# Second expert's w2 gathers between the write and the read back of the third routing's values

### Which function is being tuned?

```python
scores = scale * np.matmul(q, k.transpose(0, 1, 3, 2)) - np.log(S)   # q, k, v: 4 x 12 x 448 x 64
attn = 1.0 / (1.0 + np.exp(-scores))
x = np.matmul(attn, v)                        # as 1792 tokens x 768

# _moe_ref: N = 1792, D = 768, E = 8, F = 1024, cap = N // E
flat = (x @ w_gate).flatten()
for idx in np.argsort(-flat):                 # best (token, expert) value first
    tok, e = int(idx) // E, int(idx) % E
    if assigned[tok] >= 0 or counts[e] >= cap:
        continue
    assigned[tok] = e
    counts[e] += 1
for e in range(E):
    mask = assigned == e
    out[mask] = np.maximum(x[mask] @ w1[e], 0.0) @ w2[e]

# _moe2_ref: d_ff = 2048
h = x @ w_in
g = np.maximum(h, 0.0) + alpha * np.minimum(h, 0.0)
return g @ w_out
```

### What does the change do?

The write of the third routing's values (r = 2) and their read back are two functions now. For r = 2 the write stands where both stood, then come six of the eight w2 gathers of the second expert, then the read back, then the last two gathers (their slots, of units 14 and 15, come free during the second expert's w1 products). For the other routings both stay together. The sixth to eighth pass of routing 2 move from steps 26, 29, 30 to 29, 30, 31, and what follows them moves one step: threshold 33, flags 34, index 36, selection from 40.

```diff
@@ -400,7 +400,7 @@
                 if r == 2:
-                    passes, later = (21, 22, 23, 24, 25, 26, 29, 30), (32, 33, 35, 39)
+                    passes, later = (21, 22, 23, 24, 25, 29, 30, 31), (33, 34, 36, 40)
                 elif r == 3:
                     passes, later = range(43, 51), (53, 54, 56, STEPS + 4)
@@ -534,21 +534,33 @@
+            def store_suit(r):
+                wait(suit_done, r + 1)
+                pool.dma_start(suit_flat[r % 2].rearrange("e (p g) -> p e g", g=G), suit[:]).then_inc(suit_stored, 16)
+
+            def spread_suit(r):
+                wait(suit_stored, 16 * (r - 1))
+                pool.dma_start(rank_in[:], suit_flat[r % 2].unsqueeze(1).to_broadcast([E, DIGIT, P * G])
+                               ).then_inc(rank_loaded, 16)
+
             def repeat_suit(r):
-
-                wait(suit_done, r + 1)
-                flat = suit_flat[r % 2]
-                pool.dma_start(flat.rearrange("e (p g) -> p e g", g=G), suit[:]).then_inc(suit_stored, 16)
-                wait(suit_stored, 16 * (r - 1))
-                pool.dma_start(rank_in[:], flat.unsqueeze(1).to_broadcast([E, DIGIT, P * G])).then_inc(rank_loaded, 16)
-
+                store_suit(r)
+                spread_suit(r)
+
+            SPARE = w2_unit(1, EC) - UNIT_RING - OWN
+            assert 0 <= SPARE < EC
             for r in range(2):
                 gather_w1(r, range(WIDE_SLOT))
                 gather_x(r)
                 gather_w1(r, range(WIDE_SLOT, DC))
                 if r == 1:
-                    repeat_suit(2)
-                gather_w2(r)
+                    store_suit(2)
+
+                gather_w2(r, range(EC - SPARE))
+                if r == 1:
+                    spread_suit(2)
+                gather_w2(r, range(EC - SPARE, EC))
             for q in range(GROUPS):
```

### What did one profiled run look like?

The page is one execution under the profiler, slowest core; times in us unless marked ns, Lnnn a source line. Parts: engine busy times, 40 slices in busy tenths (PEclk is TensorE's granted clock), DMA queues, the critical chain, the costliest instruction groups (busy, mean ns, idle before and its releaser), DMA issues.

```text
span 1085.3 us, 16532 instructions
## 1 busy us (share of the span) xinstructions
PE 983.5 (91%) x6336; PEld 863.2 (80%) x6336; DVE 589.3 (54%) x1452; ACT 390.7 (36%) x628; POOL 188.3 (17%) x202
## 2 busy tenths in 40 slices
PE   5999999805978799899989999999999999999994
PEld 3666656505968689789988999999899999989993
DVE  3444444487748555974975396397629737211110
ACT  4676766401033212335422223551222356122212
POOL 0010110004250010234501003450100335100001
PEclk9999999955988899999999999999999999999998
DMA  9789897215368576757796954669696536966501
GB/s 208 223 255 262 253 267 226 114 54 198 97 189 308 197 224 172 253 196 199 222 358 209 240 194 126 185 200 373 204 250 221 154 115 193 358 237 219 187 1 51
DMA packets 121476, 222.32 MB, mean 205 GB/s; under 512 B 51424, under 2 KB 69216, under 8 KB 121408
## 3 DMA queue, kind: packets, MB, share of 16 engines
q1 hardware_dynamic: 88064, 120.34, 35.6%
q0 software_dynamic: 21280, 91.59, 27.0%
q10 hardware_dynamic: 12064, 9.47, 3.0%
HBM read 184.84 MB, written 36.52 MB: 204 GB/s over the span
## 4 chain that ended last, share of the span: by engine, by line
PE 76%; DVE 14%; ACT 3%; issue 2%; DMA 2%; POOL 1%; SPq 0%; ACTq 0%; DVEq 0%; POOLq 0%
PE psum L841 17%; PE psum L853 17%; PE psum L818 9%; PE psum L788 9%; PE psum L612 7%; PE psum L597 6%; DVE hits L1308 6%; PE psum L783 2%; PE psum L581 2%; PE psum L813 1%; PE psum L629 1%; PE psum L622 1%; DVE g_low L1232 1%; DMA raw<-in_moe_w_dram,w_idx 1%; DVE below L1227 1%
## 5 line engine op out<-in xcount | busy, mean ns | idle before, releaser
L841 PE MATMUL psum<-y_high,unit 128*128 128x448 f32 x768 | 233.0, 371 | 9.1 <-DVE y_low L1221 4.5
L853 PE MATMUL psum<-g_high,unit 128*128 128x448 f32 x768 | 231.3, 369 | 6.7 <-DVE g_low L1232 6.7
L841 PEld LDWEIGHTS psum<-y_high,unit 128*128 128x128 f32 x768 | 145.8, 190 | 22.9 <-ACT below L987 5.8
L853 PEld LDWEIGHTS psum<-g_high,unit 128*128 128x128 f32 x768 | 144.3, 188 | 21.5 <-DVE g_low L1232 10.0
L841 PE MATMUL psum<-y_low,unit 128*128 128x448 f32 x384 | 141.4, 368 | 0.0
L853 PE MATMUL psum<-g_low,unit 128*128 128x448 f32 x384 | 140.3, 365 | 0.0
L1204 DVE TENSOR_TENSOR unit<-raw,unit 128x768 fp32r<-128x768 f32 (+1 forms) x106 | 109.8, 1060 | 49.7 <-ACT unit L960 49.2
L986 ACT ACTIVATE above<-psum 128x448 f32<-128x448 f32 x64 | 34.9, 545 | 252.1 <-PE psum L841 252.1
L1227 DVE SCALAR_TENSOR_TENSOR below<-below,neg_alpha,above 128x448 f32<-128x448 f32 x64 | 43.8, 684 | 147.3 <-ACT below L987 146.7
L818 PE MATMUL psum<-h_high,unit 128*128 128x224 f32 x672 | 118.0, 279 | 6.3 <-issue 6.3
L788 PE MATMUL psum<-x_high,unit 128*128 128x224 f32 x672 | 118.8, 278 | 2.9 <-DVE unit L1204 2.9
(11 more groups left out here) (156 smaller groups left out, 1310.0 us busy)
## 6 DMA issues: line engine op xcount, KB each, us to landing
unit<-ffn_parts SPq DMA_DIRECT2D x120, 768.0 KB, 6.3
ffn_parts<-pre_parts POOLq DMA_DIRECT2D x24, 768.0 KB, 4.3
ffn_parts<-unit SPq DMA_DIRECT2D x8, 768.0 KB, 5.8
q_in<-in_q_dram SPq DMA_DIRECT2D x24, 224.0 KB, 5.2
k_in<-in_k_dram SPq DMA_DIRECT2D x24, 224.0 KB, 5.9
v_in<-in_v_dram SPq DMA_DIRECT2D x24, 224.0 KB, 5.3
x_rows<-x_tok POOLq DMA_DIRECT2D x8, 672.0 KB, 5.8
rank_in<-suit_flat POOLq DMA_DIRECT2D x6, 896.0 KB, 13.0
```

Source lines behind the costliest of these rows:

```text
L841: last = pe.matmul(psum[:, IN_BANK, 0:PAIR], w, y[:, c, :], start=(c == 0 and i == 0), stop=(c == DC - 1 and i == 2))
L853: last = pe.matmul(psum[:, OUT_BANK + d, 0:PAIR], w, g[:, m % 2, :], start=(m == 0 and i == 0), stop=(m == FC - 1 and i == 2))
```

### What were the times without the change?

| | before |
|---|---|
| three executions | 1086.79, 1088.32, 1088.34 us |
| median | 1088.32 us |
| profiled execution | 1087.04 us, span of the trace 1085.3 us |
| busy TensorE, VectorE, ScalarE, GpSimd | 983.5, 589.3, 390.7, 188.3 us |
| mean granted TensorE clock | 0.961 |
| DMA `rank_in<-suit_flat`, six times | 896 KB each, median 13.0 us from issue to landing |
| DMA `unit<-ffn_parts`, 120 times | 768 KB each, median 6.3 us |

### What was expected?

The prediction took VectorE's six passes before `y_low` to bound the first FFN product; 3.0 us from earlier passes plus 3.2 us from one pass less made 6.2 us, from 1088.32 us before to 1082.1 us, range 1079.0 to 1085.8.

### What happened to the run time?

The kernel now needs 0.61% less time.

The changed kernel takes 1081.82 us in the median (1080.33 to 1083.01), the kernel before 1087.82 us; the ratio is 0.9939, with a 95% interval of 0.9915 to 0.9963. That is 6.0 us less, where 6.2 us were summed and 1082.1 us were predicted. Four executions of each kernel were timed, one more of the kernel before than when the prediction was made (its median was 1088.32 us then).

The account below looks back on a forecast made before the run.

Parts of the forecast that it names:

- What bounds the stretch: Between second expert's w1 and first FFN products: gathers cause TensorE's 4.0 us w2 wait; VectorE's passes its 4.5 us `y_low` wait.
- One pass, 3.2 us: On VectorE before `y_low`: one pass of 3.18 us leaves the run, so the first FFN product comes 3.2 us earlier.
- Passes that begin earlier, 3.0 us: Six gathers ahead of the read back let VectorE's passes begin near 336 us instead of 339, worth 3.0 us.
- The sum 3.0 + 3.2: At the first FFN product: earlier passes and one pass less add to 6.2 us earlier.
- Nothing gives it back: Behind `y_low`: VectorE has time for the moved pass among FFN products, later steps shift whole, no loss.
- The other side: Read back lands near 343 us, passes begin 4 us later, next g held some 2 us: 1091 us; slower by over 0.2%: 0.03.

### Why was the prediction right, and why its sum was not?

The change made the kernel 6.0 us faster (1081.82 against 1087.82 us, ratio 0.9939). The main cause is the one pass of VectorE that no longer stands before `y_low`, the operand without which TensorE can't begin its first FFN product: with the passes moved and the gathers left in their old order the kernel measured 0.9944 of the time before (0.9926 to 0.9962), as fast as with both. With the gathers reordered and the passes left it measured 0.9979 and, once more, 0.9983, some 2.1 us.

The prediction added two gains, 3.0 us from passes that begin earlier and 3.2 us from one pass less. The total came out, but partly by luck: moving the pass, with the one-step shift behind it, was worth all of it by itself, through a gain in TensorE's clock that the prediction had left out, and the earlier start of the passes added nothing on top that can be measured.

- **What bounds the stretch: right.** The prediction said that the wait before w2 hangs on the gathers, that VectorE sets the first FFN product, and that TensorE's earlier end of w2 would give nothing more. TensorE ended w2 6.7 us earlier (the 4.0 us wait before it gone, and 2.7 us less work, since its granted clock was 1.00 where 4.2 us of it had been at 0.50), and its wait for `y_low` went from 4.5 to 5.9 us. The gain reached the first FFN product as 5.33 us, the passes' part.
- **One pass, 3.2 us: right.** Passes follow each other by 3.18 us in both kernels. Moving that pass and nothing else, to just behind `y_low`, gave 0.9963 (0.9947 to 0.9978).
- **Passes that begin earlier, 3.0 us: somewhat too much.** Counted from the second expert's first w1 product they began at 22.91 us instead of 25.08, 2.2 us earlier (1.8 us in a second profile). The read back landed in time, as predicted: VectorE did not wait for it. What the prediction did not see are the last two gathers, now issued behind the read back: ScalarE waited 0.90 and 0.76 us for them, and the first pass stands behind their split. So the first pass came 4.83 us behind the end of the w1 products (7.12 us in the kernel before), where in all five profiles of this order in which ScalarE did not wait for these gathers, with the first pass at the same step, it came at 3.08 us.
- **The sum 3.0 + 3.2: the step that failed, though the total was right.** The two terms don't add. Each was priced as VectorE's time, and the price of TensorE's idle time was left out, which is in its clock. In the kernel before, the first FFN unit (18 products) came behind a wait of 4.5 us and took 6.6 us at a granted clock of 0.56. With the passes alone the wait was 1.6 us, the clock 1.00, and the unit took 4.0 us: the 3.2 us became over 5. With the gathers as well, TensorE is done sooner, waits 5.9 us, and the unit takes 6.0 us at 0.61: the 2.2 us of earlier passes were paid for with 2.1 us of clock. 2.2 + 3.2 us of VectorE, 0.6 us of clock and 0.9 us further on make 6.8 us in the profiles up to the 15th g; the passes alone have 6.1 us there.
- **The clock is the cause of the slow unit.** With 45 unneeded products in the 5.9 us wait, the same unit took 3.85 us at 1.00. The kernel's time did not show the 2 us (0.9948 of before, beside 0.9940 of the changed kernel on the same chip), in part because these products ran 0.8 us too long. The Trainium skill says, in "TensorE: Matmul & The Clock Gate", "What's actually happening", that the array's clock is gated down when TensorE has been idle, to 1.2 GHz of its 2.4 GHz. The traces agree: 0.50 over the first 4.2 us of w2 behind waits of 3.4 to 4.5 us, 0.56 to 0.72 over FFN units behind waits of 4.1 to 7.3 us, and 1.00 over them behind waits of up to 1.6 us.
- **Nothing gives it back: right, with a little on top.** The prediction let all later work on VectorE shift by one step and expected no loss. With the threshold one step later, a 0.8 us wait of TensorE for the flags that follow it is gone, and the stretch from the first g to the 15th took 107.4 us instead of 108.3. In all four profiles with the threshold at its old step this wait of 0.7 to 0.8 us was there.
- **The other side did not come.** The prediction's way to a slower kernel was a read back that lands too late. That is a real danger all the same: in a kernel with one pass more behind `y_low` (0.9883 of before), the read back, put behind all eight gathers and issued 7.8 us later, made VectorE wait 4.64 us for it, and the kernel measured 0.9947.

What the gathers' order can give is seen where VectorE is out of the way. With the fifth pass also behind `y_low`, in 6.15 us of idle time of VectorE, the kernel takes 0.9883 (0.9863 to 0.9904) of the time before, 1075.14 us against 1088.99. The same passes with the old order of gathers take 0.9936: there VectorE waits 2.50 us for `y_high`, and TensorE is the later. So the order is worth 5.8 us there (on two chips, each ratio good to 0.002), some 2.1 us with the old passes, and nothing measurable with those of the change. A second pass there costs about 3 us (0.9913, with an interval that just touches that of 0.9883), since TensorE then waits 3.0 us for the first g.

Left open: the profiles of the reordered gathers alone show 3.4 and 5.4 us less up to the 15th g, and the timed runs 2.1 us by the ratios, 2.4 and 3.3 us by the medians. Behind the 15th g these two profiles took 613.7 and 612.7 us against 611.1 us of before, but such tails spread from 610.4 to 613.7 us over all the kernels here, so whether something there gives part of the gain back was not shown.

### What carries over to other kernels?

Where an engine waits for the later of two chains, price both before adding gains: one part of a change may be worth nothing, or 5.8 us, depending on where the other stands. Work that nothing needs soon belongs just behind the result that another engine waits for, as far as idle time lies there and no further (one pass gained, a second cost about 3 us). On TensorE a wait can cost more than its length (4.5 us of waiting, and 2.7 us in the products behind it): look at the granted clock of the products behind it.

### What was not expected of the hardware?

- Behind waits of 4.1 to 7.3 us the 18 products of the first FFN unit took 5.3 to 6.6 us, behind waits of up to 1.6 us 3.8 to 4.0 us. So the clock cost up to 2.7 us, more than half of the 4.5 us wait that went before. It isn't in proportion to the wait: 5.3 us behind 4.1, 6.6 us behind 4.5, 5.3 and 5.9 us behind 7.3 us.
- A gather's descriptors took GpSimd 0.94 to 1.0 us, but 1.9 to 2.0 us in some that ran while VectorE was splitting w1 units (`unit<-raw,unit`), in both kernels: three of eight before, two of the first six after (and its last one took 1.8 us). The Trainium skill has, in "GPSIMD Engine Reference", "1. Specifications", that GpSimd's SBUF interfaces are shared with VectorE, with contention from instructions of two SBUF inputs. The split is one of these, and the rows agree in part: all the slow gathers ran beside splits, but two others beside splits took only 0.95 and 1.00 us (315.18 and 322.05 us in the changed kernel). That the splits are the cause was not tested.
- These slow gathers move the read back. It was issued 2.9 to 3.0 us after the first w1 product in profiles with one gather of 1.9 to 2.0 us ahead of it, 4.1 us with two and 5.2 us with three. The two profiles of the changed kernel had two and three, and those are the ones in which ScalarE waited for both gathers behind the read back.
- The w1 products of the second expert stand behind the same 2.9 us wait of TensorE in every profile, yet took 17.9 to 19.4 us, with a granted clock of 0.76 down to 0.54 over their first 7 us. This moved the start of the passes by up to 1.5 us between profiles of kernels that don't differ there, so a profile's moments are best counted from the end of such a stretch.
